# Scatters, weight rounding and first loads rearranged in an attention + mixture-of-experts kernel

### What does this kernel compute?

```python
def attention(q, k, v, tau):                      # (4, 8, 576, 64) each
    scores = q @ k.T / sqrt(64)                   # per batch and head: 576 x 576
    thresh = max(scores, axis=-1) - tau           # tau = 0.02
    scores = where(scores >= thresh, scores, -1e9)
    attn = exp(scores - max(scores, axis=-1))
    return attn / (sum(attn, axis=-1) + 1e-9) @ v

def moe(x, modality_id, w_gate, modality_bias, w1, w2):   # x: 2304 tokens x 512, 8 experts of width 1024
    logits = x @ w_gate + modality_bias[modality_id]
    e = argmax(logits, axis=1)
    gate = softmax(logits)[e]
    return gate * (maximum(x @ w1[e], 0) @ w2[e])

def mish(x, w_in, w_out):                         # 512 -> 2048 -> 512
    h = x @ w_in
    return (h * tanh(log1p(exp(minimum(h, 20))))) @ w_out   # h > 20 passes as it is

out = mish(moe(attention(q, k, v, tau) as 2304 x 512, ...), w_in, w_out)
```

### Which lines change?

- The first load is cut in two: all keys and the first 128 queries of pair 0 (704 of 1,280 columns) first, then tau, then the rest; the other loads are issued once these have landed. For this the host's layout puts keys ahead of queries.
- Step 1's scores go into their own PSUM banks and don't wait for step 0's copies.
- `wx` is built by GpSimd inside steps 1 and 2 instead of ahead of step 0; TensorE waits for the constants at the first transposition instead of ahead of the first scores.
- The bias terms, six small VectorE operations in step 12, are spread over six steps.
- The lead expert's weights: ScalarE rounds a piece in a step, GpSimd subtracts it in the next; the pieces start two steps later.
- The third batch (b == B - 2) is scattered two tiles in a step, in three steps instead of five. The other batches stay.

```diff
--- before.py
+++ after.py
@@ -52,7 +52,7 @@
 LOAD_AT = ROUTE + RANK + 8
 CLEAR_AT = (ROUTE + RANK + 4) // TT + 2
 PIECES = WCOLS // 512
-SPLIT_AT = [c for c in range(LOAD_AT + 4, NS) if not SCATTER_AT <= (c - ROUTE) % PER <= SCATTER_AT + TT][:2 * PIECES]
+SPLIT_AT = [c for c in range(LOAD_AT + 6, NS) if not SCATTER_AT <= (c - ROUTE) % PER <= SCATTER_AT + TT][:2 * PIECES]
 ALL_CONSTS = 18
 GATE_COL, ID_COL = 0, 1
 YW = DM + 2
@@ -168,6 +168,7 @@
     consts = sem("consts")
     tau_in = sem("tau_in")
     small_in = sem("small_in")
+    first_in = sem("first_in")
     qk_in = [sem("qk_in0"), sem("qk_in1")]
     v_in = [sem("v_in0"), sem("v_in1")]
     wx_done = sem("wx_done")
@@ -194,7 +195,7 @@
     slot_done = sem("slot_done")
     lead_ready = sem("lead_ready")
     rows_full = sem("rows_full")
-    split_own = sem("split_own")
+    lead_hi_done = sem("lead_hi_done")
     ends_known = sem("ends_known")
     cleared = sem("cleared")
 
@@ -209,17 +210,32 @@
 
         return psum[:, 3, 0:P] if NS - 3 <= n < NS - 1 else psum[:, 6, P:2 * P]
 
+    def banks(n):
+
+        return (psum[:, 4:6, 0:HALF], psum[:, 6:8, 0:HALF]) if n == 1 else (a_bank, b_bank)
+
+    def lead_piece(i):
+
+        second, piece = divmod(i, PIECES)
+        cols = slice(piece * 512, piece * 512 + 512)
+        raw, hi, lo, ready = (t["wb"], w2_hi, w2_lo, t["w2_ready"]) if second else (w_raw, w1_hi, w1_lo, w1_ready)
+        return raw[:, cols], hi[:, cols], lo[:, cols], ready
+
+    def k_of(u):
+        return qk[:, u, 0:S]
+
     def q_of(u):
-        return qk[:, u, 0:S]
-
-    def k_of(u):
         return qk[:, u, S:2 * S]
 
     def sync(sp):
+        sp.dma_start(qk[:, 0, 0:S + P], io["qk"][0, :, 0:S + P]).then_inc(first_in, 16)
         sp.dma_start(taub[:], io["tau"].partition_broadcast(P)).then_inc(tau_in, 16)
-        for u in range(2):
-            sp.dma_start(qk[:, u], io["qk"][u]).then_inc(qk_in[u], 16)
-            sp.dma_start(vsb[:, u], io["v"][u]).then_inc(v_in[u], 16)
+        sp.dma_start(qk[:, 0, S + P:], io["qk"][0, :, S + P:]).then_inc(qk_in[0], 16)
+        sp.wait_ge(first_in, 16)
+        sp.wait_ge(qk_in[0], 16)
+        sp.dma_start(vsb[:, 0], io["v"][0]).then_inc(v_in[0], 16)
+        sp.dma_start(qk[:, 1], io["qk"][1]).then_inc(qk_in[1], 16)
+        sp.dma_start(vsb[:, 1], io["v"][1]).then_inc(v_in[1], 16)
         sp.dma_start(wg[:], io["w_gate"]).then_inc(small_in, 16)
         sp.dma_start(mb[:].rearrange("p m e -> p (m e)"),
                      io["mbias"].partition_broadcast(P)).then_inc(small_in, 16)
@@ -280,15 +296,16 @@
         pool.memset(evalid[REM:P, QT, :], 1.0).then_inc(consts, 1)
         pool.wait_ge(consts, ALL_CONSTS)
 
-        pool.wait_ge(small_in, 48)
-        for h in range(2):
+        def build_wx(h):
+
             rows = slice(h * D, h * D + D)
-            if h:
-                pool.wait_ge(wx_done, 2 * HP)
+            if h == 0:
+                pool.wait_ge(small_in, 48)
             for i in range(HP):
                 unit, gate = (slice(0, D), slice(D, HW)) if h else (slice(E, HW), slice(0, E))
                 pool.tensor_copy(wx[rows, i, h, unit], ident[rows, rows]).then_inc(wx_done, 1)
                 pool.tensor_copy(wx[rows, i, h, gate], wg[rows, i, :]).then_inc(wx_done, 1)
+            pool.wait_ge(wx_done, 2 * HP * (h + 1))
 
         def find_limit(n):
 
@@ -327,49 +344,50 @@
             pool.dma_start(w_raw[:], io["wa"][bass.ds(lead, 1)]).then_inc(w1_in, 16)
             pool.dma_start(t["wb"][:], io["wb"][bass.ds(lead, 1)]).then_inc(w2_in, 16)
 
-        def split_lead(raw, landed, hi, lo, ready, piece, before):
-
-            cols = slice(piece * 512, piece * 512 + 512)
-            if piece == 0:
-                pool.wait_ge(landed, 16)
-            pool.tensor_copy(hi[:, cols], raw[:, cols]).then_inc(split_own, 1)
-            pool.wait_ge(split_own, before + piece + 1)
-            low = pool.tensor_tensor(lo[:, cols], raw[:, cols], hi[:, cols].bitcast(F32), ALU.subtract)
-            if piece % 2:
+        def lead_low(i):
+
+            raw, hi, lo, ready = lead_piece(i)
+            pool.wait_ge(lead_hi_done, i + 1)
+            low = pool.tensor_tensor(lo, raw, hi.bitcast(F32), ALU.subtract)
+            if i % 2:
                 low.then_inc(ready, 1)
 
-        pool.wait_ge(wx_done, 4 * HP)
         pool.wait_ge(coef_done, 1)
         for c in range(NS + 1):
             if c < NS:
                 find_limit(c)
             if c >= 1:
                 add_eps(c - 1)
+            if 1 <= c < 3:
+                pool.wait_ge(limited, c + 1)
+                if norms(c):
+                    pool.wait_ge(summed, norms(c))
+                build_wx(c - 1)
             b, k = divmod(c - ROUTE, PER)
             k -= SCATTER_AT if b else SCATTER_AT + 4
-            if b >= 0 and 0 <= k < TT:
+            if 0 <= b < B - 2 and 0 <= k < TT:
                 scatter(b, k)
+            elif b == B - 2 and 0 <= 2 * k < TT:
+                for tt in range(2 * k, min(2 * k + 2, TT)):
+                    scatter(b, tt)
             if c == LOAD_AT:
                 load_lead()
-            if c in SPLIT_AT:
-                piece = SPLIT_AT.index(c)
-                if piece < PIECES:
-                    split_lead(w_raw, w1_in, w1_hi, w1_lo, w1_ready, piece, 0)
-                else:
-                    split_lead(t["wb"], w2_in, w2_hi, w2_lo, t["w2_ready"], piece - PIECES, PIECES)
+            if c - 1 in SPLIT_AT:
+                lead_low(SPLIT_AT.index(c - 1))
         for tt in range(TT):
             scatter(B - 1, tt)
 
     def tensor(pe):
-        pe.wait_ge(consts, ALL_CONSTS)
-
         def scores(n):
             p, tt = divmod(n, TT)
             u = p % 2
-            if tt == 0:
+            if n == 0:
+                pe.wait_ge(first_in, 16)
+            elif tt == 0 or n == 1:
                 pe.wait_ge(qk_in[u], 16 * (p // 2 + 1))
-            if n >= 1:
+            if n >= 2:
                 pe.wait_ge(copied, units(n))
+            a_bank, b_bank = banks(n)
             q, k = q_of(u), k_of(u)
             if tt < QT:
                 cols = slice(tt * P, (tt + 1) * P)
@@ -386,6 +404,8 @@
 
         def turn(n):
             w, full = n % 3, n % TT < QT
+            if n == 0:
+                pe.wait_ge(consts, ALL_CONSTS)
             pe.wait_ge(prob_done, units(n) + 1)
             if n >= 1:
                 pe.wait_ge(main_out, n)
@@ -522,6 +542,13 @@
             m = P if n % TT < QT else REM
             act.copy(otsb[:, n % 2, 0:m], ot_bank(n)[:, 0:m]).then_inc(ot_out, 1)
 
+        def lead_high(i):
+
+            if i % PIECES == 0:
+                act.wait_ge(w2_in if i else w1_in, 16)
+            raw, hi, _, _ = lead_piece(i)
+            act.copy(hi, raw).then_inc(lead_hi_done, 1)
+
         def gate_exps(b):
             act.wait_ge(le_done, b + 1)
             act.activation(le[:], le[:], ACT.Exp).then_inc(lexp_done, 1)
@@ -534,6 +561,8 @@
                 exps(c, 1)
             if c >= 2:
                 evacuate(c - 2)
+            if c in SPLIT_AT:
+                lead_high(SPLIT_AT.index(c))
             b, k = divmod(c - ROUTE, PER)
             if b >= 0 and k == 5:
                 gate_exps(b)
@@ -588,15 +617,20 @@
         step(dve.tensor_tensor(margin[:, 0:1], margin[:, 0:1], tauk[:, 2:3], ALU.add))
         dve.tensor_copy(margin[:, 1:2], margin[:, 0:1]).then_inc(coef_done, 1)
 
-        def bias_terms():
-            dve.wait_ge(small_in, 48)
-            step(dve.tensor_copy(modf[:], modi[:, :, 0]))
-            for m in range(NMOD):
-                step(dve.tensor_scalar(modeq[:], modf[:], float(m), None, ALU.is_equal))
-                eq = modeq[:].unsqueeze(2).to_broadcast([P, B * TT, E])
-                row = mb[:, m, :].unsqueeze(1).to_broadcast([P, B * TT, E])
-                step(dve.tensor_tensor(btok[:] if m == 0 else bterm[:], eq, row, ALU.mult))
-            step(dve.tensor_tensor(btok[:], btok[:], bterm[:], ALU.add))
+        def bias_terms(k):
+
+            settled()
+            eq = modeq[:].unsqueeze(2).to_broadcast([P, B * TT, E])
+            row = mb[:, max(k // 2 - 1, 0), :].unsqueeze(1).to_broadcast([P, B * TT, E])
+            if k == 0:
+                dve.wait_ge(small_in, 48)
+                note(dve.tensor_copy(modf[:], modi[:, :, 0]))
+            elif k == 2 * NMOD + 1:
+                note(dve.tensor_tensor(btok[:], btok[:], bterm[:], ALU.add))
+            elif k % 2:
+                note(dve.tensor_scalar(modeq[:], modf[:], float(k // 2), None, ALU.is_equal))
+            else:
+                note(dve.tensor_tensor(btok[:] if k == 2 else bterm[:], eq, row, ALU.mult))
 
         def copy_scores(n, h):
             w = n % 2
@@ -606,7 +640,7 @@
                     dve.wait_ge(prob_done, units(n - 1))
                     dve.wait_ge(limited, n - 1)
             dve.tensor_scalar(ssb[:, w, h * S:(h + 1) * S].rearrange("p (a q) -> p a q", a=2),
```

(8 more changed lines are left out.)

### What does the profiler show before the change?

How to read it: one execution, slowest core, us unless ns; L and a number is a source line. 1 busy time by engine, 2 the same in 40 slices (tenths; PEclk the granted TensorE clock), 3 DMA queues, 4 the chain that set the end, 5 groups by cost and what they waited for, 6 DMA issues and landing times.

```text
span 994.6 us, 17781 instructions
## 1 busy us (share of the span) xinstructions
PE 958.8 (96%) x6144; PEld 801.8 (81%) x6145; DVE 676.6 (68%) x1227; ACT 504.1 (51%) x971; POOL 485.6 (49%) x576
## 2 busy tenths in 40 slices
PE   5999999999997999999999989999999999999996
PEld 3777777777776878888887778889889888898995
DVE  5788888898893551111115489978878888788784
ACT  4666666666663242222235455555555545455552
POOL 4222225776332166400000066786787676777885
PEclk9999999999998999999999989999999999999999
DMA  3112117323111447311125300000100100000000
GB/s 113 60 49 95 50 49 282 121 72 109 67 46 55 161 126 274 91 43 43 45 75 188 123 10 1 33 33 1 33 32 1 33 32 1 33 1 1 33 1 32
DMA packets 21786, 65.86 MB, mean 66 GB/s; under 512 B 3536, under 2 KB 3536, under 8 KB 21456
## 3 DMA queue, kind: packets, MB, share of 16 engines
q1 hardware_dynamic: 14368, 39.90, 11.7%
q0 software_dynamic: 4896, 20.00, 5.7%
q10 hardware_dynamic: 2448, 5.01, 1.9%
HBM read 46.63 MB, written 18.27 MB: 65 GB/s over the span
## 4 chain that ended last, share of the span: by engine, by line
PE 55%; POOL 5%; DVE 4%; issue 3%; ACT 1%; DMA 1%; ACTq 0%; DVEq 0%; POOLq 0%; SPq 0%
PE psum L1320 5%; PE psum L1306 5%; PE psum L1304 5%; PE psum L1305 5%; PE psum L1322 5%; PE psum L1321 5%; PE psum L985 3%; PE psum L987 3%; PE psum L986 3%; PE psum L1012 3%; PE psum L1014 3%; PE psum L1013 3%; DVE rr L1418 2%; PE psum L996 2%; POOL g_lo L1265 1%
## 5 line engine op out<-in xcount | busy, mean ns | idle before, releaser
L1418 DVE RECIPROCAL rr<-rr 128x384 f32<-128x384 f32 x96 | 244.1, 2543 | 9.2 <-ACT rr L1366 9.2
L503 ACT ACTIVATE prob<-ssb,smin 128x576 f32<-128x576 f32 x144 | 111.6, 776 | 90.5 <-DVE ssb L608 90.5
L1254 POOL TENSOR_TENSOR uu<-uu,ex 128x384 f32<-128x384 f32 x96 | 97.2, 1013 | 106.6 <-ACT uu L1360 106.1
L608 DVE TENSOR_SCALAR_CACHE_REDUCE ssb<-psum,tauk 128x576 f32<-128x576 f32 x144 | 112.4, 814 | 46.8 <-PE psum L381 46.5
L1304 PE MATMUL psum<-x2T_hi,w_in_hi 128*128 128x384 f32 x384 | 131.0, 341 | 1.7 <-DVE x2T_lo L1436 1.7
L1306 PE MATMUL psum<-x2T_hi,w_in_lo 128*128 128x384 f32 x384 | 129.7, 338 | 0.0
L1305 PE MATMUL psum<-x2T_lo,w_in_hi 128*128 128x384 f32 x384 | 129.1, 336 | 0.0
L299 POOL TENSOR_TENSOR limit<-smin,margin 128x2 f32<-128x2 f32 (+1 forms) x80 | 59.2, 740 | 138.5 <-DVE ssb L608 138.3
L1066 DVE TENSOR_TENSOR hT_lo<-psum,hT_hi 128x512 fp32r<-128x512 f32 x38 | 26.2, 691 | 140.7 <-ACT hT_hi L1043 135.6
L1320 PE MATMUL psum<-w_hi,g_hi 128*128 128x512 f32 x288 | 115.3, 400 | 6.5 <-POOL g_lo L1265 6.5
L1322 PE MATMUL psum<-w_hi,g_lo 128*128 128x512 f32 x288 | 114.5, 398 | 0.0
(11 more groups left out here) (206 smaller groups left out, 2214.2 us busy)
## 6 DMA issues: line engine op xcount, KB each, us to landing
qk<-in_qk_dram SPq DMA_DIRECT2D x16, 640.0 KB, 4.0
vsb<-in_v_dram SPq DMA_DIRECT2D x16, 512.0 KB, 3.5
xrow<-xs ACTq DMA_DIRECT2D x17, 288.0 KB, 2.9
ys<-ysb SPq DMA_DIRECT2D x19, 257.0 KB, 3.2
stage<-in_w_in_dram POOLq DMA_DIRECT2D x16, 256.0 KB, 3.6
wa<-in_wa_dram SPq DMA_DIRECT2D x8, 512.0 KB, 7.2
wb<-in_wb_dram SPq DMA_DIRECT2D x8, 512.0 KB, 10.4
xs<-zrow SPq DMA_DIRECT2D x11, 288.0 KB, 3.0
```

Of the source, the lines that this page charges most:

```text
L503: act.activation(prob[:, n % 3, cols], ssb[:, w, cols], ACT.Exp, bias=smin[:, w, h:h + 1], scale=-1.0).then_inc(exp_done, 1)
L608: dve.tensor_scalar(ssb[:, w, h * S:(h + 1) * S].rearrange("p (a q) -> p a q", a=2), b_bank if h else a_bank, factor, BIG, ALU.mult, ALU.m ...
L1418: dve.reciprocal(rr[:, n % 4], rr[:, n % 4]).then_inc(r_done, 1)
```

### How long did it take before?

| | before |
|---|---|
| median of 3 runs | 996.15 us (995.56 to 996.52) |
| the profiled execution's own time | 996.23 us |
| its span | 994.6 us |
| TensorE busy (matmul) | 958.8 us, 96% of the span |
| VectorE busy | 676.6 us, 68% |
| ScalarE busy | 504.1 us, 51% |
| GpSimd busy | 485.6 us, 49% |
| ScalarE copy of 128x512 (L1037) | 598 ns mean |
| GpSimd rounding of 128x512 (L335) | 836 ns mean, 16 times |
| GpSimd subtraction of 128x512 (L337) | 1,273 to 1,277 ns mean, 16 times |
| GpSimd indirect scatter (L321) | 1,220 ns mean, 15 times in the first 320 us |

### Did it help?

New time over old: 0.9864, so faster.

| | before | after |
|---|---|---|
| median, beside each other | 996.05 us (995.56 to 996.52, 4 runs) | 982.67 us (981.29 to 983.27, 4 runs) |
| ratio, 95% interval | | 0.9864 (0.985 to 0.9877) |
| the profiled execution's own time | 996.23 us | 981.29 us |
| its span | 994.6 us | 979.6 us |
| start of the transposition of step 5 / 44 / 67 / 77 / 79 | 35.67 / 180.02 / 267.62 / 304.78 / 321.61 us | 30.58 / 174.07 / 262.49 / 299.64 / 308.26 us |

A forecast was written before the change was run, and what follows sets the result against it. Attention, the first 307 us, runs with TensorE almost gapless, so only its gaps can be won. From 996.15 us, gains of 3.0 + 1.5 + 0.5 + 7.1 = 12.1 us give 984.0 us, range 981.0 to 989.0.

The forecast's parts named there:

- start: Start of attention: an earlier first matmul and most of VectorE's 2.39 us wait between steps 0 and 1, 3.0 us gained.
- bias terms: Attention, the one step that held the bias terms: 0.5 us gained.
- the weights' pieces: Splitting the first expert's weights during attention: rounding moves from GpSimd to ScalarE, 1.5 us of TensorE's gaps taken back.
- hand-over: End of attention: the last scatter goes out two steps earlier, all 5.44 us of wait go, with the clock 7.1 us.
- The extra work on GpSimd: Third batch's steps: the second scatter (1.4 us) delays a limit by about 1 us, which VectorE needs only a step later.
- The clock term: Behind the hand-over's gap: granted clock 0.76, work at the lower level; without the gap about 1.7 us more gained.
- the smaller first load: Kernel start: 55% of the load frees the first scores, about 1.2 us earlier, an estimate.
- step 1's own banks: Start of attention: step 1's scores get their own banks, which takes most of VectorE's 2.39 us wait.
- The failed step: Weight splitting: TensorE's idle 0.85 and 1.13 us placed in the stretches where GpSimd rounds and subtracts.
- The strongest way to slower: ScalarE's 16 roundings delay the transposes by 9.6 us and the hand-over waits as long: 1002.7 us; slower overall 0.03.

### Why the change made the kernel faster, and where the forecast's terms were off

The forecast was 984.0 us against 982.67 measured: 12.1 us of gain forecast, 13.4 measured. Attention runs in 80 steps (0 to 79), and the start of each step's last transposition, in the traces before and after, gives the parts: start 5.1 us (3.0 forecast), bias terms 0.9 (0.5), the weights' pieces -0.8 (1.5), hand-over 8.2 (7.1). The main cause was read rightly. That the sum came so close is in part luck: one term was 2.3 us too large and three together 3.6 us too small.

**The main cause is the hand-over to the expert.** TensorE stood 5.44 us for the first expert rows, which could not be loaded until the third batch's last scatter had landed. The forecast said that two scatters a step would bring that one out two steps earlier and the whole wait would go. It did: the row load is issued at 297.21 us and TensorE takes the rows at 301.66 without idle time. With the third batch alone put back to one tile a step the kernel took 991.74 us, 9.1 more than the changed kernel (7.5 by the last attention step of its profiled run), and TensorE's wait of 5.5 us was back. The extra work on GpSimd, a second scatter of about 1 us a step, cost nothing: steps 74 to 77 keep the changed kernel's lead (5.14 us at each).

**The clock term was right in kind and too small: 1.7 us forecast, 2.8 measured.** The forecast added 1.7 us to the idle time, without a working, because the granted clock was down behind it (0.76 in the window from 306 to 320 us before, 1.00 after). Of the 8.2 us, 5.4 are idle time and 2.8 the work that no longer runs at the lower level. The lower level is 1.2 GHz, the upper 2.4; the four transpositions behind the gap took 1.06 us at the one and 0.60 at the other. The Trainium skill, page "TensorE: Matmul & The Clock Gate", section "Part 1: The HAM clock gate", says that the array's clock goes down to 1.2 GHz after idleness and back to 2.4 after sustained work; the traces agree in kind. The price of a gap is not a fixed function of its length: with the third batch alone put back the slower work was 2.1 us behind a gap of 5.5 us, and a kernel with the last scatter only one step earlier (988.3 us) stood 2.12 us and paid 3.9 us in the last two attention steps, 1.8 us of it slower work.

**The start was mis-sized: 3.0 us forecast, 5.1 measured** (with it undone the kernel took 987.84 us). The forecast took 1.2 us for the smaller first load, where the first matmul came 2.10 us earlier (with one whole load 984.83 us, and at step 5 2.2 us later), and so 1.8 us for step 1's own banks, where the kernel with the shared banks was 3.2 us later at step 5 (985.32 us). Two things were missed. TensorE, with two steps of scores back to back, runs the third at 0.40 us a matmul at 10.0 us, where before it was at 0.68 until after 15.5; the windows show a granted clock of 1.00 there all the same, so this is read from the matmul's length, and that it is the clock is not shown. And the row weights, which the forecast didn't price: left ahead of step 0 they make the kernel take 989.73 us, because GpSimd then waits for the small loads until 12.6 us and VectorE's first mask 5.98 us for GpSimd. In the kernel before, GpSimd's limit was ready at 13.68 us and VectorE came to its mask at 13.80, a slack of 0.1 us; a faster start alone would have run into them.

**The weights' pieces had the wrong sign: 1.5 us of gain forecast, 0.8 us of loss measured** (from the last transposition of step 44 to that of step 67, 87.60 us before, 88.42 after; with GpSimd rounding in its old steps and all else changed 87.57 and 982.4 us). The failed step is what the gaps were put down to. The forecast saw TensorE idle where GpSimd rounds and subtracts, took less work on GpSimd for less of the gap, and didn't price the steps in which the moved pieces would fall. The gaps came from single subtractions that fell on VectorE's small routing operations. In the kernel before, two such operations took 1.16 and 1.20 us beside a subtraction, in steps 45 and 47; with the subtractions left out they take 0.20. In the changed kernel a copy of 0.17 us that started 0.06 us behind GpSimd's subtraction took 1.24, and an addition of 0.19 us took 0.90. So the change won about what was forecast, 1.6 us, in steps 45 to 47, and lost 2.3 us in 51, 52, 65 and 67, where the moved subtractions met other routing operations. Two kernels show the cause. With the subtractions left out and ScalarE's rounding kept, the 23 steps took 85.10 us and the kernel 980.31, where the changed kernel beside it took 983.18. With all 16 pieces in place but kept out of the steps with crowded routing work, they took 85.24 us and the kernel 980.39. What the choice of the engine for the rounding is worth by itself isn't shown, as it also moves each subtraction by a step. The trace's own label, TensorE waiting for `otsb` (ScalarE's copy of the attention output), names the last link of that chain and not its cause: ScalarE itself had just waited 1.55 us for VectorE's copy of the scores.

The Trainium skill, page "SBUF — State Buffer", section "SBUF: two separate sides", says that VectorE and GpSimd share one pair of ports as an exclusive lock, for VectorE operations in a two-port mode or, against a GpSimd operation that reads SBUF, with two inputs in SBUF, and that the second to start waits for the whole of the other. The traces agree: all four operations above end within 0.1 us of GpSimd's end.

**The bias terms** had 0.5 us in the forecast; in the trace the step that held them got 0.86 us shorter. With them alone put back that step took 4.11 us against 3.37, but the median moved by 0.2 us only, within the noise, so in the whole time it isn't shown.

**The strongest way to slower didn't come.** The forecast had feared that ScalarE's roundings would land on the path to the transpositions, 9.6 us. They are 16 of 0.63 us, 10 us in all, and lie in time in which it waits for VectorE: in the kernel that keeps them and drops the subtractions, steps 44 to 63 take 70.52 us, and the same stretch of the batch before, which has no pieces, takes 70.51 in the changed kernel. Behind the hand-over TensorE is dense and kept the whole lead (13.6 us at the first mish matmul, 567.0 against 553.4).

**What two traces alone would give wrongly.** The profiled pair differs by 15.0 us in span, where the steps explain 13.35 and the medians differ by 13.4. The other 1.4 us appear behind the first mish matmul, where both kernels have a TensorE gap of 3.9 us and run slower behind it, for longer in the run before. Two runs of the changed kernel differ there in the same way. In the 8 us from that gap's end the granted clock was, in the profiled run of the changed kernel, in a second one of it and in the run before:

```profile
568.00:576.00 8.00, 8.00 (x32) 6.89 (x33) 8.00 (x8) 4.90 (x9) 6.91 (x7) 0.82 0.00 0
568.60:576.60 8.00, 8.00 (x27) 6.90 (x28) 7.44 (x8) 4.39 (x9) 6.82 (x6) 0.67 0.00 0
581.50:589.50 8.00, 7.96 (x26) 6.93 (x27) 7.06 (x8) 4.00 (x8) 6.87 (x6) 0.62 0.00 0
```

(Columns: window, length, busy us of PE, PEld, DVE, ACT and POOL, granted clock, DMA share, GB/s.) The second run of the changed kernel was 0.33 us later than the first at the last attention step and 1.7 us longer in span. So 1.4 of the 15.0 us can't be put down to the change. Why the slow stretch is longer in one run than in another isn't shown.

### What carries over to other kernels?

When one engine waits for a chain of DMAs behind another engine's issues, look at how those issues are spread over the steps: packing the last of them earlier cost nothing here, where that engine had room, and the wait's price is the gap plus the slow matmuls behind it (5.4 plus 2.8 us, and 5.5 plus 2.1 in another run). Before moving work off GpSimd, look which small VectorE operations stretch beside it; choosing the step may be worth more than choosing the engine. When two runs of one kernel differ by a microsecond, compare the same stretch in several traces before giving the difference to an edit. When the head of a pipeline is made faster, list what was hidden beside it by tenths of a microsecond, since that is what it meets next.

### What did the runs show of the hardware that was not expected?

- A VectorE operation of 0.17 us took 1.24 us and one of 0.19 us 0.90 beside a GpSimd subtraction of 128x512; GpSimd's own took 1.86 in place of 1.27 us when it began 0.09 us behind a VectorE mask of 128x576.
- After a TensorE gap of 2.12 us the granted clock fell to 0.72 on average over the 6 us behind it, not at once but about 1 us into the work; in the 6 us behind a 5.5 us gap it was 0.65.
- Behind one and the same TensorE gap of 3.92 to 3.93 us, in the mish network, matmuls ran slow for 3.0 us in one run of the changed kernel and 5.2 in another, and 6.0 in a run of the kernel before. The span behind the first mish matmul was 426.2 to 426.5 us in eight profiled runs and 427.3 to 427.7 in the other six.
- At the start of the kernel the same matmul takes 0.68 us and later 0.40 us while the granted clock reads 1.00 throughout, in the kernel before and in the changed one.
- The changed start, in nine profiled runs of kernels that share it, put step 5's transposition at 30.2 to 30.8 us in seven and at 31.5 to 31.6 in two, with step 0's at 11.4 to 11.9 and at 13.4 to 13.6.
